# Written-out loops and an earlier normalisation in a three-part kernel

### What does this kernel compute?

```python
def _moe_ref(x, w_in, w_out):            # x 1536x320, w_in 320x2048
    h = x @ w_in
    g = h * (1.0 / (1.0 + np.exp(-1.702 * h)))
    return g @ w_out

def _moe2_ref(x, domain_probs, w1, w2):  # 4 experts, 320x1024 each
    p = domain_probs / (domain_probs.sum(-1, keepdims=True) + 1e-09)
    out = np.zeros((N, D), dtype=np.float32)
    for e in range(E):
        h = np.maximum(x @ w1[e], 0.0)
        out += p[:, e:e + 1] * (h @ w2[e])
    return out
```

### Which lines change?

The hardware loops (`Fori`) over the two groups with attention and over the two expert rounds become loops at build time, on every engine: the bodies stand in the program twice, with constant offsets and semaphore values. On VectorE the four instructions that normalise `probs` move from behind the third group's work to ahead of it.

```diff
-        with sp.Fori(0, NG - 1) as g:
+        for g in range(NG - 1):
             for q in range(UPG):
                 next_unit(UPG * g + UPG + q, q % 2)
...
-        with pe.Fori(0, NG - 1) as g:
+        for g in range(NG - 1):
             ffn_group(g, True)
         ffn_group(NG - 1, False)
 
-        with pe.Fori(0, 2) as r:
+        for r in range(2):
             for j in range(3 * SLOTS + 1):
...
-        with act.Fori(0, NG - 1) as g:
+        for g in range(NG - 1):
             ffn_group(g, True)
         ffn_group(NG - 1, False)
-        with act.Fori(0, 2) as r:
+        for r in range(2):
...
-        with dve.Fori(0, NG - 1) as g:
+        for g in range(NG - 1):
             ffn_group(g, True)
-        ffn_group(NG - 1, False)
-
         dve.wait_ge(probs_in, 16)
         link(v.tensor_reduce(psumr[:, :], probs[:, :, :], AX.X, ALU.add))
         link(v.tensor_scalar(psumr[:, :], psumr[:, :], 1e-9, None, ALU.add))
         link(v.reciprocal(psumr[:, :], psumr[:, :]))
         v.tensor_tensor(probs[:, :, :], probs[:, :, :], psumr[:, :].unsqueeze(2).to_broadcast([P, NU, NE]),
                         ALU.mult).then_inc(probs_ready, 1)
+        ffn_group(NG - 1, False)
 
         dve.wait_ge(probs_ready, 1)
         dve.wait_ge(acc_zero, 1)
-        with dve.Fori(0, 2) as r:
+        for r in range(2):
...
-        with pool.Fori(0, NG - 1) as g:
+        for g in range(NG - 1):
```

### Where does the old version spend its time?

One profiled execution on the slowest core, in us unless ns is written; L12 is line 12 of the kernel. 1 busy time (PEld: TensorE's weight loads), 2 busy tenths in 40 slices (PEclk: granted clock), 3 DMA queues, 4 the chain that ended last, 5 costly groups with the idle time before them and its releaser, 6 DMA issues.

```text
span 642.6 us, 9277 instructions
## 1 busy us (share of the span) xinstructions
PE 604.1 (94%) x3502; PEld 530.4 (83%) x3502; DVE 254.4 (40%) x461; ACT 172.3 (27%) x352; POOL 183.6 (29%) x121
## 2 busy tenths in 40 slices
PE   2685899999999999998999999999989999999998
PEld 2675688887888888886999999999869999999998
DVE  2668243434434354336333333333323333333333
ACT  2353443435434343332111111111021111111110
POOL 3667553524535225664032022311320000000000
PEclk9999999999999999998999999999999999999999
DMA  5685333222330012230011101110200000000012
GB/s 183 203 290 172 99 96 89 59 81 58 94 92 2 0 50 91 90 99 32 1 51 41 50 1 41 50 42 1 67 26 1 1 0 1 1 0 1 1 42 82
DMA packets 13139, 38.25 MB, mean 60 GB/s; under 512 B 1552, under 2 KB 5552, under 8 KB 13104
## 3 DMA queue, kind: packets, MB, share of 16 engines
q1 hardware_dynamic: 13104, 37.75, 18.4%
HBM read 35.68 MB, written 2.06 MB: 59 GB/s over the span
## 4 chain that ended last, share of the span: by engine, by line
PE 88%; DVE 6%; DMA 2%; issue 1%; ACT 1%; SPq 0%; POOL 0%; DVEq 0%; ACTq 0%
PE bank L391 10%; PE bank L390 10%; PE bank L389 10%; PE bank L400 9%; PE bank L399 9%; PE bank L398 9%; PE bank L386 5%; PE bank L387 5%; PE bank L409 4%; PE bank L411 3%; PE bank L410 3%; PE bank L366 3%; DVE yatt L651 2%; PE bank L345 2%; PE bank L414 2%; PE bank L413 2%
## 5 line engine op out<-in xcount | busy, mean ns | idle before, releaser
L593 ACT ACTIVATE g_hi<-bank 128x512 fp32r<-128x512 f32 x96 | 57.4, 598 | 279.3 <-PE bank L391 279.3
L400 PE MATMUL bank<-dn_hi,g_hi 128*128 128x320 f32 x384 | 118.7, 309 | 0.0
L399 PE MATMUL bank<-dn_lo,g_hi 128*128 128x320 f32 x384 | 118.6, 309 | 0.0
L398 PE MATMUL bank<-dn_hi,g_lo 128*128 128x320 f32 x384 | 118.5, 309 | 0.0
L391 PE MATMUL bank<-xT,up_hi 128*128 128x512 f32 (+1 forms) x288 | 113.3, 394 | 2.5 <-issue 2.5
L767 DVE SCALAR_TENSOR_TENSOR g_lo<-bank,g_hi 128x512 fp32r<-128x512 f32 x96 | 66.1, 691 | 123.4 <-ACT g_hi L593 123.2
L390 PE MATMUL bank<-xT,up_lo 128*128 128x512 f32 (+1 forms) x288 | 113.4, 394 | 0.0
L389 PE MATMUL bank<-xT,up_hi 128*128 128x512 f32 (+1 forms) x288 | 113.3, 393 | 0.0
L777 DVE SCALAR_TENSOR_TENSOR acc<-bank,probs,acc 128x320 f32<-128x320 f32 x96 | 52.9, 551 | 101.7 <-PE bank L400 101.7
L398 PEld LDWEIGHTS bank<-dn_hi,g_lo 128*128 128x128 f32 x384 | 72.1, 188 | 0.9
L399 PEld LDWEIGHTS bank<-dn_lo,g_hi 128*128 128x128 f32 x384 | 72.1, 188 | 0.9
(11 more groups left out here) (109 smaller groups left out, 727.6 us busy)
## 6 DMA issues: line engine op xcount, KB each, us to landing
up_raw<-up_d SPq DMA_DIRECT2D x12, 768.0 KB, 5.4
negB<-floors_d SPq DMA_DIRECT2D x12, 512.0 KB, 3.6
kvo<-kvo_d SPq DMA_DIRECT2D x12, 488.0 KB, 5.6
dn_raw<-down_d SPq DMA_DIRECT2D x8, 640.0 KB, 3.9
qk<-qk_d SPq DMA_DIRECT2D x24, 160.0 KB
dw_raw<-down_d SPq DMA_DIRECT2D x4, 640.0 KB, 10.4
carB<-carries_d SPq DMA_DIRECT2D x24, 80.0 KB
out_d<-acc SPq DMA_DIRECT2D x2, 640.0 KB, 3.2
```

The source lines that it names most:

```text
L398: mm(dst[:, 0:DM], g_lo[:, par, f, toks], dn_hi[s][:, f, :], start=f == 0, stop=False)
L399: mm(dst[:, 0:DM], g_hi[:, par, f, toks], dn_lo[s][:, f, :], start=False, stop=False)
L400: last = mm(dst[:, 0:DM], g_hi[:, par, f, toks], dn_hi[s][:, f, :], start=False, stop=f == NF - 1)
L593: go(g_hi[:, j % 2, f, :], UPB[f][:, :], ACT.Relu).then_inc(hi2_done, 1)
```

### What were the times without the change?

| | before |
| --- | --- |
| median of three runs | 642.85 us |
| profiled execution: its own time / its span | 644.42 us / 642.6 us |
| TensorE matmul busy (PE) | 604.1 us, 94% |
| VectorE busy (DVE) | 254.4 us, 40% |
| ScalarE busy (ACT) | 172.3 us, 27% |
| GpSimd busy (POOL) | 183.6 us, 29% |
| chain that ended last | PE 88%, DVE 6%, DMA 2%, issue 1%, ACT 1% |
| instructions fetched by DMA | 26 packets, 0.43 MB and 9 packets, 0.07 MB |
| mean granted TensorE clock | 0.997 of full speed |

### What was predicted before the run?

TensorE was taken to bound the kernel, busy for 604.1 of 642.6 us. From 642.85 us, 2.5 for the move and 4.0 for straight code came off, giving 636.35, with some tenths more 636.0 us; range 632.5 to 640.5.

### Did it help?

The edit saved 1.3% of the run time.

The changed kernel took 635.64 us (median of four runs, 634.70 to 636.35) against 642.75 us for the kernel before (four runs, 640.56 to 646.01). The ratio of the two is 0.987, with a 95% interval of 0.9838 to 0.9903: about 1.3% faster.

A forecast was written before the change was run, and what follows sets the result against it.

The forecast's parts named there:

- three waits of TensorE: 2.5 us for the expert part's first low part, issue waits of 1.5 and 2.5 us where the second expert round begins.
- Take off the whole 2.5 us: Expert part's first low part: with the normalisation ahead of the third group, its multiply no longer delays it, 2.5 us less.
- the sum: Whole kernel: 642.85 - 2.5 - 4.0 = 636.35 us, and 636.0 us with some tenths for constant offsets.
- GpSimd has little work there: Third group's start: a reason why the moved normalisation should take VectorE about 1 us, not 3.0 us for two instructions.
- about 1 us in all and no wait: Third group's start: VectorE's time for the moved normalisation, within a slack of 1.4 us before TensorE needs the low part.
- Straight code should remove 4.0 us: Second expert round's start, at the loop's return: written-out code removes TensorE's issue waits of 1.5 and 2.5 us.
- The way it could have ended slower: Second passes, groups and rounds: instruction waits of 4.0 us each, plus 1.6 us at third group; about 646 us; slower 0.06.
- some tenths: First two groups: constant offsets give some tenths of a us more, taking 636.35 to 636.0 us.

### Why was the prediction right?

The prediction gave 636.0 us, and the time was 635.64 us. It held that only three waits of TensorE matter, that moving the normalisation takes one away and writing out the loops the other two, and that nothing comes in exchange. The changed kernel shows none of the three. Its gain has two halves that were measured apart: the normalisation moved alone gave a ratio of 0.9942 (0.9902 to 0.9981) to the kernel before, all loops written out alone 0.9911 (0.9881 to 0.994), both together 0.987 (0.9838 to 0.9903). The main cause is that TensorE, which bounds this kernel, no longer stands still 6.5 us: 2.5 us for a low part held up by the normalisation, and 1.5 and 2.5 us for its own instructions at the second expert round.

**"Take off the whole 2.5 us" for the move: right, and too small in the profile.** The first product behind the wait came 2.7 us earlier relative to the one before it. Behind the wait the kernel before also had a stretch at half clock (granted clock 0.50, products at 0.43 us instead of 0.23), in which ten products cost 1.7 us more. That term is missing from the sum. It is not certain per wait: half clock followed the wait for the low part in the profiles of the kernel before and of the kernel with only the loops written out. It didn't follow that wait where only TensorE's loop over the rounds was written out (2.7 us) or where unused products were added near the start (2.6 us). With only the normalisation moved it followed a 3.1 us wait at the second round.

The mean granted clock, which is on record for every execution, says how often it came. A profile with one such stretch has a mean of 0.997, one without has 1.0; behind which wait the stretch lay, the mean doesn't say. All 24 executions of the kernel before beside the experiments had 0.997 or less (0.991 to 0.997), as had all five with only the loops written out and six of seven with only the normalisation moved; all four of the changed kernel had 1.0. So the kernel before paid for half clock in every one of these executions, and the changed kernel in none of its four. It doesn't explain the spread of the kernel before (639.95 to 649.09 us against 1.7 us for four runs of the changed kernel): with only TensorE's loop over the rounds written out, the fastest execution (635.45 us) had 0.997 and the slowest (640.01 us) had 1.0. Where that spread comes from stays open.

**Why the multiply took 2.75 us: contention, which the prediction only hinted at by "GpSimd has little work there".** The same multiply took 0.21 us in its new place. In its old place it started at 293.46 us and ended with this GpSimd instruction (timeline of the kernel before; start, us, line):

```profile
291.41 1.72 POOL L857 CAST dn_hi<-dn_raw 128x1280 fp32r<-128x1280 f32 x1
293.21 2.92 POOL L859 TENSOR_TENSOR dn_lo<-dn_raw,dn_hi 128x1280 fp32r<-128x1280 f32 x1
```

GpSimd's subtraction ended at 296.13 us, VectorE's multiply of 48 elements a partition at 296.21 us; the tiny addition in front (0.89 us against 0.17 after) ended at 293.18 us and GpSimd's conversion at 293.13 us. Three more kernels kept the old place, and in each the multiply took 2.73 us and ended 0.06 to 0.07 us behind GpSimd's subtraction. In the new place GpSimd ran nothing from 227.6 to 240.3 us. No run moved GpSimd's work instead, so the cause rests on these coincidences and on the change of place. The Trainium skill, "SBUF — State Buffer", section "Who interferes with whom", states that a VectorE instruction with two SBUF inputs contends with a GpSimd instruction that reads SBUF and that the later one waits it out; the trace agrees with the multiply in both places. The changed kernel still has one such case: the instruction that writes `xT` (L667) took 0.69 us at 231.20 us and 2.03 us at 289.23 us, where a subtraction of GpSimd ran until 290.71 us; no wait of TensorE came from it. The forecast of "about 1 us in all and no wait" came to 0.92 us and no wait.

**"Straight code should remove 4.0 us": right in the sum, wrong in the reading.** Both waits were taken as the price of the loop's return, and they are two things. The changed kernel with TensorE's loop over the rounds put back waited only 0.94 us and took 636.39 us. The second wait, of 2.5 us in the kernel before and of 3.1 us with the normalisation moved alone, depends on where TensorE's loop starts in its code: with 40 unused products added near the program's start, which shift it by 80 instructions, and every loop kept, it vanished and 1.2 us remained, though every other engine still returned to its loop. Code comes in blocks of 16 KB. Behind the return the following block is fetched only some 5 us after the first (4.6 to 5.2 us in all five profiles with this loop). In the kernel before TensorE stopped after seven products, which is read as the end of the first block; the trace has no addresses, but counts of instructions fit this: in blocks of 256, the loop starts 37 instructions further on in the kernel that had it put back and 80 further on with the added products, and neither stopped a second time. The Trainium skill, "Runtime: NRT & Kernel Launch", section "Instruction fetch mechanics", states 16 KiB blocks of 256 instructions and a fetch before execution goes on when the target of a taken branch is not in the buffer; the records agree with both (16,384 bytes a fetch, 255 instructions of TensorE between fetches on average, a fetch at the return), and add what the following block costs.

**Which loops counted: one.** TensorE's loop over the rounds, written out alone, gave 0.9898 (0.9855 to 0.9941), no less than all loops on all engines (0.9911). The loops over the groups cost next to nothing: TensorE waited 0.6 us at the second group's start before and 0.4 us after. Their body of some 525 products was fetched once: the kernel before has no fetch of a 16 KB block between 131.6 us and 228.6 us, that is, none in the second pass. The body of the rounds, some 960 products, was fetched again in the second round.

**The way it could have ended slower,** waits for instructions in every second pass of the written-out code, did not come. The changed kernel fetches its code for the second group, at 153.6, 170.3, 189.8 and 205.9 us, and TensorE waits for none of it: straight code is fetched ahead.

**What the number owes to chance.** The sum took 6.5 us and some tenths off, and the medians differ by 7.1 us, the profiled spans by 9.7 us: 2.7 and 1.7 us at the low part, 4.4 us at the second round (1.7 + 2.7), 0.7 us of start-up that the change has no part in, and 0.2 us elsewhere. By the ratio the gain is 8.4 us (642.75 x 0.013), with an interval of 6.2 to 10.4 us. So the sum lies at the low end, and what it lacks is about the size of the clock term, 1.7 us. The 4.0 us for the loops held because both waits were read from this kernel's own profile, not because a loop's return costs that much: with TensorE's loop starting elsewhere in its code the return cost 0.9 to 1.3 us.

### What carries over to other kernels?

When a tiny VectorE instruction takes microseconds, look at what GpSimd does at that moment, and move it to where that engine rests: here 2.75 us became 0.21 us. Count a wait of the bounding engine at its length and look for half clock behind it, which here cost 1.7 us on top of 2.5 us. And before all loops are written out, look at issue waits just behind the return of a loop that is refetched: one loop on the bounding engine may carry the whole gain of the loops, and a shift of its start, by 80 instructions here, a good part of it.

### What was not expected?

- A hardware loop's return cost 0.9 to 1.5 us of TensorE's time in the five profiles that have one in the rounds, and a second wait of 2.5 to 3.1 us came or not by where the loop's start lay: 40 unused products made the difference.
- The kernel with all loops kept, those products added and the normalisation moved reached a ratio of 0.9858, against 0.987 of the changed kernel: writing out the loops is one way to take the waits away, not the only one.
- Half clock began behind waits of 2.5, 2.5 and 3.1 us in three profiles and did not behind waits of 2.7 and 2.6 us in two others, nor behind the kernel before's own second wait of 2.5 us at the round's start. By the mean clock it came in all 24 executions of the kernel before beside the experiments and in none of the changed kernel's four.
- A loop body of some 525 products of TensorE was not fetched again in its second pass; one of some 960 was.
